# Router logits of a fused attention and mixture-of-experts kernel: one batch at a time, or one pair of heads at a time

## What was changed

Logits group by group for each pair.

Every pair's group now gets its own logits matmuls with one chunk of features (2 tiles x 1 chunk, each started and ended in PSUM), in the loop turn after its rows were transposed. VectorE copies the first pair's result to SBUF and adds the other three to it; ScalarE no longer copies logits. The rows turned need a ring of two small buffers instead of two whole batches. The logits' place in PSUM moves from the second `TX_ps` bank to the end of the bank that holds `O_ps`. For that bank new waits order the engines: `normalise(n)` waits for the logits matmuls of group n-2, `attend` and `score_sinks` wait for logits that VectorE has read. On TensorE the logits matmuls now come before `turn_chunk`, not after it.

```diff
-        xT_rows = [carve(DC * S).rearrange("p (j s) -> p j s", j=DC),
-                   turned_space[:].rearrange("p a b -> p (a b)").rearrange("p (j s) -> p j s", j=DC)]
+        xT_rows = [carve(2 * P) for _ in range(2)]
...
-        LG_ps = TX_ps[:, 1, 3 * P:3 * P + 4 * E]
+        LG_ps = O_ps_bank[:, 3 * P:3 * P + 4 * E]
...
             def score_sinks(m):
...
+                if m >= 2:
+                    pe.wait_ge(logits_added, GROUPS * m - 4)
...
             def turn_probs(n):
...
-                if closed(n - 4):
-                    pe.wait_ge(logits_copied, closed(n - 4))
...
             def attend(n):
...
+                if n >= 3:
+                    pe.wait_ge(logits_added, n - 2)
...
             def turn_x(n):
...
-                if closed(n - 1):
-                    pe.wait_ge(logits_copied, closed(n - 1))
...
             def gate_logits(n):
                 m, g = pair_of(n)
-                b = m // PB
+                j = m % PB
                 pe.wait_ge(x_copied, n + 1)
-                pe.wait_ge(sinks_copied, min(n + 4, NG))
-                if closed(n - 1):
-                    pe.wait_ge(logits_copied, closed(n - 1))
-                if n == GROUPS * PB - GROUPS:
+                if n == 0:
                     pe.wait_ge(gate_in, 32)
+
+                pe.wait_ge(x_ready, min(n + 2, NG))
+                if n:
+                    pe.wait_ge(logits_added, n)
                 for ii in range(2):
-                    i = 2 * g + ii
-                    for j in range(DC):
-                        last = pe.matmul(LG_ps[:, 2 * E * ii:2 * E * ii + 2 * E], xT_rows[b][:, j, i * P:(i + 1) * P],
-                                         wg[:, j, :], start=(j == 0), stop=(j == DC - 1))
+                    last = pe.matmul(LG_ps[:, 2 * E * ii:2 * E * ii + 2 * E], xT_rows[n % 2][:, ii * P:(ii + 1) * P],
+                                     wg[:, j, :], start=True, stop=True)
                 last.then_inc(gated, 1)
...
                     attend(n - 1)
+                if n >= 3:
+                    gate_logits(n - 3)
                 if n + 4 < 3 * PAIRS:
                     turn_chunk(n + 4, TX_ps[:, 0, :])
-                if n >= 3 and closes_batch(n - 3):
-                    gate_logits(n - 3)
                 if 2 <= n < NG + 2:
                     turn_x(n - 2)
...
             def copy_x(n):
                 m, g = pair_of(n)
                 act.wait_ge(x_turned, n + 1)
-                act.activation(xT_rows[m // PB][:, m % PB, 2 * g * P:2 * (g + 1) * P], GT_ps, ACT.Copy).then_inc(x_copied, 1)
-
-            def copy_logits(n):
-                m, g = pair_of(n)
-                t = NI * (m // PB) + 2 * g
-                act.wait_ge(gated, GROUPS * (m // PB) + g + 1)
-                act.activation(logits[:, t:t + 2, :].rearrange("p t e -> p (t e)"), LG_ps, ACT.Copy).then_inc(logits_copied, 1)
+                if n >= 2:
+                    act.wait_ge(gated, n - 1)
+                act.activation(xT_rows[n % 2], GT_ps, ACT.Copy).then_inc(x_copied, 1)
...
             def normalise(n):
...
                 dve.wait_ge(attended, n + 1)
+                if n >= 2:
+
+                    dve.wait_ge(gated, n - 1)
...
+            def add_logits(n):
+                m, g = pair_of(n)
+                t = NI * (m // PB) + 2 * g
+                dve.wait_ge(gated, n + 1)
+                some = logits[:, t:t + 2, :].rearrange("p t e -> p (t e)")
+                if m % PB == 0:
+                    dve.tensor_copy(some, LG_ps).then_inc(logits_added, 1)
+                else:
+                    dve.wait_ge(logits_added, n)
+                    dve.tensor_tensor(some, LG_ps, some, ALU.add).then_inc(logits_added, 1)
...
-            for n in range(NG + 1):
+            for n in range(NG + 3):
...
-                if n >= 1:
+                if 1 <= n <= NG:
                     normalise(n - 1)
+                if n >= 3:
+                    add_logits(n - 3)
...
-            dve.wait_ge(logits_copied, 2 * GROUPS)
+            dve.wait_ge(logits_added, NG)
```

More of the change, by code:

```diff
@@ L242, in build @@
         attended, x_ready, norm_step = sem("attended"), sem("x_ready"), sem("norm_step")
-        x_turned, x_copied, gated, logits_copied = sem("x_turned"), sem("x_copied"), sem("gated"), sem("logits_copied")
+        x_turned, x_copied, gated, logits_added = sem("x_turned"), sem("x_copied"), sem("gated"), sem("logits_added")
         xs_stored = sem("xs_stored")
@@ L335, in pair_of @@
             return n // GROUPS, n % GROUPS
[L337 to L342, removed]
         @block.sync
@@ L898, in _ @@
                     copy_chunk(n + 4, TX_ps[:, 0, :])
-                if n >= 3 and closes_batch(n - 3):
-                    copy_logits(n - 3)
                 if 2 <= n < NG + 2:
```

## The computation

```python
a = softmax(where(is_sink | in_window, q @ k.T / 8, -1e9))
x = (a @ v).transpose(0, 2, 1, 3).reshape(1536, 512)   # 8 heads x 64
logits = x @ w_gate                                    # 512 x 8
noise_scale = np.log1p(np.exp(x @ w_noise))            # 512 x 8
noisy_logits = logits + noise_scale * noise
top2 = the two largest of 8, softmax over the two
out[rows of e] += weight * (relu(x[rows of e] @ w1[e]) @ w2[e])
y = silu(out @ w_in) @ w_out
```

## The kernel as it stood

| what | value |
|---|---|
| median of 3 runs | 839.66 us |
| profiled execution, its own time | 843.8 us |
| its span in the profile | 842.1 us |
| TensorE busy | 737.7 us (88%) |
| VectorE busy | 505.2 us (60%) |
| ScalarE busy | 294.8 us (35%) |
| mean granted clock of TensorE | 0.931 |
| last logits copied, first VectorE operation on them | 174.84 us after the start |
| TensorE busy from 30 to 70 us | 40.00 of 40.00 us, clock 1.00 |

### Profiler output for the unedited kernel

One profiled execution on the slowest core, in us unless ns is written; L12 is line 12 of the kernel. 1 busy time (PEld: TensorE's weight loads), 2 busy tenths in 40 slices (PEclk: granted clock), 3 DMA queues, 4 the chain that ended last, 5 costly groups with the idle time before them and its releaser, 6 DMA issues.

```text
span 842.1 us, 21308 instructions
## 1 busy us (share of the span) xinstructions
PE 737.7 (88%) x7578; PEld 560.9 (67%) x7579; DVE 505.2 (60%) x875; ACT 294.8 (35%) x528; POOL 88.8 (11%) x157
## 2 busy tenths in 40 slices
PE   3999999824698989899898989856999999999998
PEld 3888887724576667567667757625777777677775
DVE  1877468567658775838567496837666663333332
ACT  2554234313334432424344253314353533222221
POOL 3000000002101020101102010113221200000000
PEclk8999578956699999999999999997999999999999
DMA  9569300205515361434407143535211100000001
GB/s 169 150 124 315 63 1 1 76 1 185 177 55 169 124 230 45 142 136 138 161 31 243 37 142 145 191 106 161 71 50 50 50 2 2 14 25 25 25 26 38
DMA packets 73515, 81.98 MB, mean 97 GB/s; under 512 B 42432, under 2 KB 48576, under 8 KB 73472
## 3 DMA queue, kind: packets, MB, share of 16 engines
q1 hardware_dynamic: 62432, 59.55, 23.3%
q0 software_dynamic: 4400, 14.42, 5.7%
q10 hardware_dynamic: 6640, 7.42, 2.5%
HBM read 65.91 MB, written 15.47 MB: 97 GB/s over the span
## 4 chain that ended last, share of the span: by engine, by line
PE 65%; DVE 12%; issue 9%; ACTq 3%; ACT 3%; DVEq 3%; DMA 2%; POOL 2%; POOLq 0%
PE TX_ps L712 4%; PE S_ps L712 4%; PE TX_ps L713 4%; PE TX_ps L714 4%; PE S_ps L713 4%; PE S_ps L714 4%; PE PT_ps L725 4%; PE PT_ps L727 4%; PE O_ps L727 4%; PE O_ps L725 4%; PE PT_ps L726 4%; PE O_ps L726 4%; DVE w_abs L1107 4%; DVE rings L1141 3%; PE S_ps L576 2%
## 5 line engine op out<-in xcount | busy, mean ns | idle before, releaser
L712 PE MATMUL S_ps<-turned_space,rings 128*128 128x128 f16 x832 | 146.7, 224 | 19.0 <-DVE turned_space L1282 13.4
L712 PE MATMUL TX_ps<-turned_space,rings 128*128 128x128 f16 x832 | 143.4, 221 | 19.5 <-issue 8.9
L713 PE MATMUL S_ps<-turned_space,rings 128*128 128x128 f16 x832 | 146.6, 224 | 0.0
L714 PE MATMUL S_ps<-turned_space,rings 128*128 128x128 f16 x832 | 146.5, 224 | 0.0
L713 PE MATMUL TX_ps<-turned_space,rings 128*128 128x128 f16 x832 | 143.3, 221 | 0.0
L714 PE MATMUL TX_ps<-turned_space,rings 128*128 128x128 f16 x832 | 143.2, 221 | 0.0
L884 ACT ACTIVATE rings<-stage,w_scale 128x1024 f32 (+1 forms) x80 | 85.6, 1137 | 63.8 <-DVE w_scale L1126 41.8
L712 PEld LDWEIGHTS S_ps<-turned_space,rings 128*128 128x128 f16 x832 | 83.5, 100 | 27.4 <-issue 23.7
L712 PEld LDWEIGHTS TX_ps<-turned_space,rings 128*128 128x128 f16 x832 | 82.3, 99 | 28.1 <-issue 20.6
L1141 DVE SCALAR_TENSOR_TENSOR rings<-stage,w_scale,rings 128x1024 f32 (+1 forms) x80 | 97.6, 1280 | 5.6 <-ACT rings L884 4.3
L1107 DVE TENSOR_REDUCE w_abs<-stage 128x1 f32<-128x4096 f32 x18 | 79.5, 4418 | 15.5 <-issue 15.4
(11 more groups left out here) (217 smaller groups left out, 1193.8 us busy)
## 6 DMA issues: line engine op xcount, KB each, us to landing
stage<-in_moe_w SPq DMA_DIRECT2D x16, 2048.0 KB, 9.4
y_sorted<-y_sb ACTq DMA_DIRECT2D x28, 256.0 KB
stage<-in_moe_w_in SPq DMA_DIRECT2D x2, 2048.0 KB, 9.3
stage<-in_moe_w_out SPq DMA_DIRECT2D x2, 2048.0 KB, 10.0
x2T<-in_q SPq DMA_DIRECT2D x16, 192.0 KB, 3.7
x2T<-in_k SPq DMA_DIRECT2D x16, 192.0 KB, 4.1
rings<-in_v SPq DMA_DIRECT2D x16, 192.0 KB, 4.2
x_rows<-x_sb SPq DMA_DIRECT2D x12, 256.0 KB, 3.4
```

Source lines behind the costliest of these rows:

```text
L712: pe.matmul(h, w_hi_c, xT[parity][:, c, :], start=(c == 0), stop=False)
L713: pe.matmul(h, w_hi_c, xT[parity][:, DC + c, :], start=False, stop=False)
L714: last = pe.matmul(h, w1_v2[:, ring, 1, c, f * P:(f + 1) * P], xT[parity][:, c, :], start=False, stop=(c == DC - 1))
```

## Expected

The prediction took TensorE to bound the kernel in attention. 5 us from replacing the clusters, less 2 us for VectorE, plus 5 us from the clock made 8 us of gain: 832 us, between 822 and 843.

## Timing with the edit

Faster: a run takes 1.6% less time than it did.

| | before | changed |
|---|---|---|
| median of 4 runs each | 839.77 us | 828.48 us |
| range | 839.04 to 844.65 us | 822.41 to 831.96 us |
| ratio, with its 95% interval | 1 | 0.9841 (0.9808 to 0.9874) |
| profiled execution: span, mean granted clock | 842.1 us, 0.931 | 820.6 us, 0.956 |
| first router operation on the logits | 174.84 us | 153.69 us |

The kernel is 1.6% faster, 11.3 us by the medians. The two profiled executions lie 21.5 us apart, since the profiled one is the fastest of the changed kernel's four runs; the other three had clocks of 0.944 to 0.946. So the profile shows where the time can go, and the medians how much of it is usual.

A forecast was written before the change was run, and what follows sets the result against it.

The forecast's parts named there:

- TensorE bounds attention, and VectorE has idle time: In attention TensorE is busy 13.51 of 14 us at full clock; VectorE works 9.60 us, often idle until scores arrive.
- Removing the clusters and adding 24 small groups leaves 5 us, most of it behind the last attention work: In attention, six clusters (some 15.5 us) and 2.4 us of waits go, 24 groups cost about 13 us: 5 us gain.
- 2 us for VectorE's additions and waits: In attention, 24 small additions and the gate matmul wait fit idle time except in the last third: 2 us cost.
- 5 us from the clock, if thin matmuls packed together bring it down: After the first clusters, low clock costs about 8 us; spreading thin matmuls saves half or all: 5 us counted.
- The other side: In every attention turn x_ready comes later, VectorE bounds the loop: 24 x 0.4 us plus half clock, 850 us; chance slower 0.11.

## Looking back

### Why the prediction was right, and which of its terms were off

The main cause of the measured outcome: TensorE spends less time at half clock. In seven runs of the kernel before its mean granted clock was 0.929 to 0.939, in four of the changed kernel 0.944 to 0.956. The span times (1 - clock) times 2 is the time at half clock: a median of 112.5 us before and 90.9 us after. 21.6 us less at half speed are worth some 10.8 us by this estimate, against 11.3 us measured by the medians. (That the span times the clock hardly moves, medians of 783.5 and 782.5 us, is the same sum read the other way, and no second proof.) Part of the 21.6 us is shorter work where the clock is low anyway, at the end of attention: the two long clusters there ran at half clock and gave up 4.95 us of it. The rest is attention work that no longer runs at half clock.

In the kernel before, each of a batch's last three groups had a cluster of 16 logits instructions, placed after the transposes of new heads' data, and TensorE then stopped for 0.47 us until ScalarE had copied the logits. What gives the time back is mostly one side of the change: the logits matmuls go ahead of those transposes and the stop is gone. With that order alone in the kernel before, on TensorE and ScalarE, it took 829.6 us against 843.2 us beside it (ratio 0.9855, 0.9827 to 0.9883), while the whole change reached 0.9841 (0.9808 to 0.9874). With the clusters of 16 back in the changed kernel and its order and bank kept, it took 829.4 us against 841.3 us (ratio 0.9897). The direct cost of the three stops in the first batch is only 1.4 us.

Point by point, as the prediction put it (groups are the 24 of attention, counted from 0; times between them run from one first matmul of `attend` to another):

- *TensorE bounds attention, and VectorE has idle time.* Right. In the first batch each changed turn takes 0.41 us more on average (47.29 - 43.58 us over 9 turns), about the 0.43 us of its 4 added matmuls. Where VectorE bounds a turn, they cost 0.06 to 0.30 us (turns to groups 16 and 19, against the two kernels with the second batch's clusters back).
- *Removing the clusters and adding 24 small groups leaves 5 us, most of it behind the last attention work.* Right in place, and about right in sum. (24 groups with a third at half clock are 13.7 us by its own figures and not 13, which would leave 4.2 us.) In the first batch clusters and spread matmuls cancel: +3.71 us over nine turns against -4.01 us over the three that had clusters (19.78 to 15.77 us with no change of clock). At the end the three clusters of 1.76, 3.39 and 3.61 us became 0.79, 1.00 and 1.05 us. That is 5.92 us less; the last `attend` ran at half clock in this trace and took 1.48 us more, the rest 0.25 us less, and the way to the router came out 4.69 us shorter. In the second batch the spread matmuls cost 2.6 us over the seven turns (to groups 15 to 19, 22 and 23) that can be set beside those of the kernel with that batch's clusters back. With the stops of 1.4 us the whole is a saving of 0.3 + 1.4 - 2.6 + 4.7 = 3.8 us.
- *2 us for VectorE's additions and waits.* Too much for the first batch, where its operations of 0.18 us and its wait for the logits matmuls stay in its idle time, as the turn grew by no more than the matmuls. For the last third no run separates this term from the others; the last addition does stand on the way to the router (0.19 us).
- *5 us from the clock, if thin matmuls packed together bring it down.* This is the term that was mis-sized, and its reason was only half of one. By the medians the clock gave some 7.5 us by an estimate, the 11.3 us less the 3.8 us above. In the profiled pair it gave more: from group 11 to 14 alone 31.42 - 19.78 = 11.64 us lie between the kernel before and the one with clusters but without stops, of which 1.4 us are the stops themselves. Packed thin matmuls need not bring the clock down: in that kernel all three clusters ran between 80 and 96 us at a clock of 1.00. In traces of three other kernels with clusters and no stops it did fall, behind the second cluster. Longer stops without clusters, put into the changed kernel (834.8 us), left the clock at 1.00 from 84 to 104 us, though it fell behind a later wait of 0.69 us for VectorE, at 112 us. The kernel before had clusters and stops together. Its clock fell behind the first cluster already, at 84 us, and in all 18 of its runs beside the experiments the mean was 0.929 to 0.939.
- *The other side: the 4 matmuls delay VectorE until it bounds the loop, and the clock drops more often, 850 us.* It did not come. VectorE's merges still waited 8.6 us for scores; 9.9 us with the clusters put back, and 19.3 us in the kernel before, where TensorE was slower.

The Trainium skill, in "TensorE: Matmul & The Clock Gate", section "A second HAM failure mode: psum-queue depth-cycling", tells of a kernel whose clock swings because TensorE idles briefly and often between groups of matmuls. This case agrees in part: taking out stops of 0.47 us moved the time by 1.45%. But a trace with three stops of 0.7 us and no clusters kept its clock of 1.00 from 84 to 104 us.

Open: why the clock falls behind some clusters and some waits and not behind others, and how its gain divides exactly between the stops and the clusters. Runs of one kernel differ by up to 12 us in this (825.95 and 837.98 us with the first batch's clusters back). Taken together the runs give a rough division. Four kernels with the first batch's clusters and without the stops had ratios of 0.9855 to 0.9903 to the kernel before beside them; with the first batch spread it was 0.9869, and with both spread 0.9841. So the larger part of the gain goes with the stops. Of 18 runs with the first batch's clusters and no stops 10 took more than 833 us, and of 8 with that batch spread none did. What remains for the spreading itself is the end of attention, 3.6 to 4.7 us in the traces, and a clock that falls more seldom in the first batch: it stayed at 1.00 from 84 to 104 us in all three traces in which that batch's logits are spread, and in one of the five with clusters.

### What to carry to other kernels

When an accumulated result must be copied by another engine before TensorE can go on in that bank, put independent TensorE work between the two; here moving one call on each of two engines gave 1.45%, over eight times the length of the stops removed, most of it through the clock. Expect such a factor only where the clock is seen to fall near the stops. Work that is gathered for the end of a phase runs with nothing to cover it: spread over the turns it cost 0.41 us in each where TensorE was the bound, and saved 4.7 us at the end. Look at the granted clock in stretches before crediting a change with its whole difference: here the saving apart from the clock was some 3.8 of 11.3 us by an estimate.

### What the runs showed of the hardware that was not expected

- The clock can fall while TensorE hardly pauses: with clusters and no stops it was 0.60 from 84 to 104 us at 20.00 of 20 us busy.
- The same instructions under the same order can get either clock. Two kernels alike up to there, 0.17 us apart in time, ran the work between their second and third clusters one at 1.00 and the other at 0.50.
- Stops of 2.1 us in all between 84 and 104 us, without clusters, left the clock at 1.00, where 0.49 us of stops between clusters came with 0.59. In the same trace it fell behind a wait of 0.69 us at 112 us.
